# Attention: the coefficients of a head computed by Pool next to its combination

## The edit

The sum, the reciprocal and the product with the gates move from DVE's `coefficients`, which goes, into POOL's `finish_head`. The reciprocal becomes a power with exponent -1, read from a third column of `eps`. POOL waits for DVE's gathered outputs of the head (`o_ready`) instead of the coefficients. Each step still waits for the one before it.

```diff
@@ -69,7 +69,7 @@
         ident = sh["ident"]
         ident_bf = sb("ident_bf", [P, P], BF16)
         causal_bf = sb("causal_bf", [P, P], BF16)
-        eps = sb("eps", [P, 2])
+        eps = sb("eps", [P, 3])
         gates = sb("gates", [P, B * H, 2])
         gtmp = sb("gtmp", [P, B * H])
         gtmp2 = sb("gtmp2", [P, B * H])
@@ -235,6 +235,7 @@
             pool.wait_ge(consts_ready, 3)
             pool.tensor_copy(ident_bf[:, :], ident[:, :]).then_inc(consts_ready, 1)
             pool.wait_ge(pads_ready, PADS)
+            pool.wait_ge(gate_chain, 6)
 
             def split_qk(n):
                 pool.wait_ge(qk_loaded, 32 * (n + 1))
@@ -275,6 +276,15 @@
 
             def finish_head(h):
                 n, a = h // 2, h % 2
+                pool.wait_ge(o_ready, NT * (h + 1))
+                pool.tensor_tensor(den[:, :, :], o_sb[a][:, :, D::DV],
+                                   bass.AP(eps, 0, [[3, P], [0, NT], [1, 2]]), ALU.add).then_inc(fin_chain, 1)
+                pool.wait_ge(fin_chain, 2 * h + 1)
+                pool.tensor_tensor(rden[:, :, :], den[:, :, :],
+                                   bass.AP(eps, 2, [[3, P], [0, NT], [0, 2]]), ALU.pow).then_inc(fin_chain, 1)
+                pool.wait_ge(fin_chain, 2 * h + 2)
+                pool.tensor_tensor(coef[a][:, :, :], rden[:, :, :], gates[:, h:h + 1, :].to_broadcast([P, NT, 2]),
+                                   ALU.mult).then_inc(coef_ready, 1)
                 pool.wait_ge(coef_ready, h + 1)
                 if h > 0:
                     pool.wait_ge(x_ready, h)
@@ -447,6 +457,7 @@
         def _(dve):
             dve.memset(eps[:, 0:1], 1e-9).then_inc(gate_chain, 1)
             dve.memset(eps[:, 1:2], 1e-6).then_inc(gate_chain, 1)
+            dve.memset(eps[:, 2:3], -1.0).then_inc(gate_chain, 1)
             for i in range(2):
                 dve.memset(o_sb[i][TAIL:P, FULL, :], 1.0).then_inc(pads_ready, 1)
                 dve.memset(v_hl[i][:, :, :, 0, D].bitcast(F32), 1.0).then_inc(pads_ready, 1)
@@ -458,11 +469,11 @@
                 dve.memset(probs[i][:, S:W], 0.0).then_inc(pads_ready, 1)
             dve.wait_ge(gate_exp, 1)
             dve.tensor_scalar(gtmp2[:, :], gtmp2[:, :], 1.0, None, ALU.add).then_inc(gate_chain, 1)
-            dve.wait_ge(gate_chain, 3)
+            dve.wait_ge(gate_chain, 4)
             dve.reciprocal(gates[:, :, 1], gtmp2[:, :]).then_inc(gate_chain, 1)
-            dve.wait_ge(gate_chain, 4)
+            dve.wait_ge(gate_chain, 5)
             dve.tensor_scalar(gates[:, :, 0], gates[:, :, 1], -1.0, 1.0, ALU.mult, ALU.add).then_inc(gate_chain, 1)
-            dve.wait_ge(gate_chain, 5)
+            dve.wait_ge(gate_chain, 6)
 
             def phi_sum(n):
                 dve.wait_ge(phi_exp, n + 1)
@@ -503,19 +514,6 @@
                                       "p (m x) -> p m x", m=2)[:, :, 0:2 * DV].rearrange("p m (t c) -> p m c t", t=2),
                                   AX.X, ALU.add).then_inc(o_ready, 1)
 
-            def coefficients(h):
-                a = h % 2
-                dve.wait_ge(o_ready, NT * (h + 1))
-                dve.tensor_tensor(den[:, :, :], o_sb[a][:, :, D::DV],
-                                  bass.AP(eps, 0, [[2, P], [0, NT], [1, 2]]), ALU.add).then_inc(fin_chain, 1)
-                dve.wait_ge(fin_chain, 2 * h + 1)
-                dve.reciprocal(rden[:, :, :], den[:, :, :]).then_inc(fin_chain, 1)
-                dve.wait_ge(fin_chain, 2 * h + 2)
-                if h >= 2:
-                    dve.wait_ge(parts_done, 2 * (h - 1))
-                dve.tensor_tensor(coef[a][:, :, :], rden[:, :, :], gates[:, h:h + 1, :].to_broadcast([P, NT, 2]),
-                                  ALU.mult).then_inc(coef_ready, 1)
-
             phi_sum(0)
             for g in range(STEPS + 6):
                 if g < STEPS:
@@ -524,8 +522,6 @@
                     low_probs(g - 3)
                 if 0 <= g - 5 < STEPS:
                     gather_out(g - 5)
-                if g >= 10 and g % NT == 0:
-                    coefficients(g // NT - 2)
                 if g % (2 * NT) == 4 and g // (2 * NT) + 1 < PAIRS:
                     phi_sum(g // (2 * NT) + 1)
```

## The program it belongs to

```python
def _attn_ref(q, k, v, M_prev, z_prev, beta):      # B, H, S, D = 4, 8, 576, 64
    scores = scale * q @ k.T                        # causal mask, minus the row's maximum
    a = np.exp(scores)
    a /= a.sum(-1, keepdims=True) + 1e-09
    local = np.matmul(a, v)
    q_p = phi(q)                                    # elu(q) + 1
    mem_ret = np.einsum('bhsd,bhde->bhse', q_p, M_prev)
    mem_norm = np.einsum('bhsd,bhd->bhs', q_p, z_prev)[..., None] + 1e-06
    mem_out = mem_ret / mem_norm
    g = 1.0 / (1.0 + np.exp(-beta))[None, :, None, None]
    return (g * mem_out + (1 - g) * local).astype(np.float32)
```

## The kernel as it stood

| | us |
|---|---|
| median of 3 runs | 1393.14 |
| lowest and highest | 1392.11, 1397.37 |
| profiled execution, its own time | 1396.2 |
| span of its profile | 1394.5 |
| POOL busy in the span | 577.0 |
| DVE busy in the span | 855.1 |
| PE busy in the span | 1160.1 |

### One profiled run, no edit

One profiled execution on the slowest core, in us unless ns is written; L12 is line 12 of the kernel. 1 busy time (PEld: TensorE's weight loads), 2 busy tenths in 40 slices (PEclk: granted clock), 3 DMA queues, 4 the chain that ended last, 5 costly groups with the idle time before them and its releaser, 6 DMA issues. The chain is left out here.

```text
span 1394.5 us, 21917 instructions
## 1 busy us (share of the span) xinstructions
PE 1160.1 (83%) x6132; PEld 946.9 (68%) x6132; DVE 855.1 (61%) x1614; ACT 548.9 (39%) x1096; POOL 577.0 (41%) x595
## 2 busy tenths in 40 slices
PE   2988888898799999999999999287777766777775
PEld 2877777777588888888888887165555555565554
DVE  2678777776423333333333332478888889888885
ACT  2556655563312111121111111255455545555453
POOL 5688887883100000010001000265565556655563
PEclk9999999998899999999999999599999999999998
DMA  6878898772300000000000003220302604401300
GB/s 132 200 202 206 219 234 222 198 196 69 118 16 16 16 16 31 15 15 15 31 15 15 15 16 121 96 82 31 136 31 77 206 23 151 149 23 49 118 20 1
DMA packets 66939, 123.43 MB, mean 89 GB/s; under 512 B 9946, under 2 KB 21506, under 8 KB 66886
## 3 DMA queue, kind: packets, MB, share of 16 engines
q1 hardware_dynamic: 62278, 111.27, 28.2%
q0 software_dynamic: 4608, 11.51, 2.8%
HBM read 70.60 MB, written 16.23 MB: 62 GB/s over the span
## 5 line engine op out<-in xcount | busy, mean ns | idle before, releaser
L1455 DVE TENSOR_TENSOR wL<-w_sb,wH 128x512 fp32r<-128x512 f32 x250 | 278.3, 1144 | 29.0 <-ACT wH L1336 25.6
L1225 POOL TENSOR_TENSOR wL<-w_sb,wH 128x512 fp32r<-128x512 f32 x150 | 210.1, 1426 | 36.5 <-ACT wH L1336 36.0
L740 POOL DMA_INDIRECT idlist<-ids,pos x18 | 18.9, 1048 | 448.7 <-DVE pos L980 448.7
L925 DVE TENSOR_TENSOR gs<-pg,sig 128x512 f32<-128x512 f32 x54 | 37.3, 691 | 243.7 <-ACT sig L863 243.7
L1336 ACT ACTIVATE wH<-w_sb 128x512 fp32r x300 | 166.4, 619 | 36.3 <-issue 20.8
L1275 PE MATMUL ph<-wH,cxH 128*128 128x512 f32 x200 | 85.7, 429 | 74.5 <-DVE wL L1455 69.9
L1275 PE MATMUL pyc<-wH,hH 128*128 128x512 f32 x200 | 92.1, 460 | 55.9 <-DVE hL L1471 55.9
L863 ACT ACTIVATE sig<-pg 128x512 f32<-128x512 f32 x54 | 32.3, 598 | 248.1 <-PE pv L777 248.1
L367 PE MATMUL heads_out<-v_hl,pTH 128*128 128x208 f32 x480 | 129.3, 300 | 0.0
L369 PE MATMUL heads_out<-v_hl,pTL 128*128 128x208 f32 x480 | 123.0, 288 | 0.0
L1275 PEld LDWEIGHTS ph<-wH,cxH 128*128 128x128 f32 x200 | 38.0, 190 | 102.2 <-DVE wL L1455 89.9
(11 more groups left out here) (187 smaller groups left out, 3049.3 us busy)
## 6 DMA issues: line engine op xcount, KB each, us to landing
w_sb<-w SPq DMA_DIRECT2D x64, 512.0 KB, 4.1
kH_st<-kH SPq DMA_DIRECT2D x64, 144.0 KB, 2.7
kL_st<-kL SPq DMA_DIRECT2D x64, 144.0 KB, 3.1
gv_raw<-gv_chunks SPq DMA_DIRECT2D x12, 512.0 KB, 5.6
v_raw<-v_pairs SPq DMA_DIRECT2D x16, 320.0 KB, 4.1
y_mid<-yr SPq DMA_DIRECT2D x18, 264.0 KB, 2.1
q_raw<-q_pairs SPq DMA_DIRECT2D x16, 288.0 KB, 3.7
k_raw<-k_pairs SPq DMA_DIRECT2D x16, 288.0 KB, 5.1
```

What stands on the lines that cost most here:

```text
L1225: pool.tensor_tensor(wL[:, half, i, :], raw(slot, half, i), wH[:, half, i, :].bitcast(F32), ALU.subtract).then_inc(w_low_pool, 1)
L1455: dve.tensor_tensor(wL[:, half, i, :], raw(slot, half, i), wH[:, half, i, :].bitcast(F32), ALU.subtract).then_inc(w_low_dve, 1)
```

## A guess before measuring

Pool was taken to pace the attention: 2.6 us a head added against 1.5 us of room, 1.1 us over, 35 us over 32 heads, of which 32 counted, giving 1425 us, range 1386 to 1475 us.

## Timing with the edit

Change in run time: +2.5%.

| | before | changed |
|---|---|---|
| median, us | 1392.62 (4 runs) | 1427.85 (4 runs) |
| lowest and highest, us | 1389.47, 1397.37 | 1424.68, 1430.01 |
| ratio to before | | 1.0251 [1.0227, 1.0276] |
| span of the profiled execution, us | 1394.5 | 1424.3 |
| last addition of the combination starts at, us | 350.7 | 382.8 |

The changed kernel is 2.5% slower, 35 us by the medians and 29.8 us between the two profiled executions. The profiles show all of it in the attention: the last head is combined 32.1 us later, and what follows does not take longer. (The attention ends at 350.7 us before, later than the roughly 300 us stated above; the window of 60 to 300 us lies inside it.)

The account below looks back on a forecast made before the run.

Parts of the forecast that it names:

- the roughly 300 us stated above: The change acts only in the attention, about the first 300 us; the stages behind it keep their times.
- The sum: On Pool: 2.6 us a head, 1.1 us more than its room; 35 us over 32 heads, 32 counted, 1425 us.
- its largest term: The power on Pool, taken as about 2 us of the 2.6 us a head.
- Pool then paces the loop: In the attention, Pool's 1.1 us a head over its room sets the pace; next pair's splits queue behind the combination.
- The relieved vector engine gives nothing back while Pool paces: In the attention, over 0.95 us a head removed from the vector engine gains nothing while Pool paces.
- The relief can reach only some of it: TensorE idles on the low parts about 0.9 us a head; the vector engine's relief recovers only some of that.
- the case of a cheap power: Strongest other side: power nearly as cheap for ten elements as one; TensorE regains 0.25 us a head, 1385 us.
- Pool still fits: With a cheap power, about 1.2 us for the three operations fits Pool's 1.5 us idle time a head; 1385 us.

Follow-up runs that it names:

- the kernel with one-input forms: The kernel before, with DVE's sum and product each written as two one-input tensor_scalar operations instead of one two-input operation: 1406.37 us, ratio 1.0105.

## Afterwards

### Why the prediction was right, and where its reasons were not

**Main cause, shown.** Each head's coefficients take 2.6 us on POOL, of which the power is 1.97 us. POOL had 1.5 us of idle time a head; it ran out, and POOL is full in the attention. It was busy 199 of 240 us before and 230 us after, the rest being turn-around between its own operations, and a pair of heads takes 22.2 us instead of 19.8 us. With a multiplication in the power's place the kernel took 1387 us instead of 1428 us; with a power of five elements instead of ten, 1409 us.

**The sum, right, its largest term by luck.** The prediction took a power of 2 us, found 1.1 us a head too much for POOL, and forecast 32 to 35 us more, 1425 us. The power took 1.965 us, and the result is 35 us. Per pair: twice 2.6 us added less 3.0 us of idle time is 2.2 us, and 2.4 us were measured. The room of 1.5 us was read from the profile, but the 2 us were a guess between two bounds, a fixed price (0.57 us) and one by the element (3.8 us), and that it came within 2% was luck. The runs settled it: about 0.4 us fixed and 0.155 us for each element.

**"Pool then paces the loop", right, but not the whole.** The path was the one named: the splits of the next pair come late, and PE waits 33.4 us in 240 for the stacked k where it waited 2.3 us. But 11 of the 35 us came back with no operation taken off POOL: 1417 us with POOL's operations in another order, and 1417 us as well with PE made to wait at the start of a pair for the six transfers that its first head needs, and not for all twelve. In the middle pairs POOL's time still paces. With the split wait they took 22.1 us, 1.1 us less over all twelve, and the rest of the gain lies at both ends of the attention. With the other order they took 21.6 us, and POOL's busy time a pair fell as much, from 21.3 to 20.7 us (an estimate: its busy share of 240 us times the period), its cast of k from 1045 to 667 ns. At the ends the length of the way from POOL's split to PE costs time besides, and the sum, which counted 32 heads alike but for 3 us, did not have it.

**"The relieved vector engine gives nothing back while Pool paces", right.** With DVE doing its old work besides, unread, the changed kernel took 1424 us, within 4 us of 1428 us and not slower.

**"The relief can reach only some of it", too small.** The prediction bounded the relief by PE's idle time on the low parts, 0.9 us a head, counted 0.25 us of it, and gave the case of a cheap power 1385 us. With the coefficients left out on both engines the kernel took 1366 us, 28.6 us less than before, 0.9 us a head. PE's idle time is not where most of it came from. By an estimate from the rows (busy share of 240 us times the period) PE was busy 17.6 us a pair before and 16.4 us without the coefficients, and idle 2.2 and 1.5 us: 1.2 of the 1.9 us saved are a shorter busy time for the same 135 products a pair, which goes with a higher granted clock, 1.00 and 0.99 instead of 0.96 and 0.95. What the operations held up on the way, the row maxima behind them in DVE's order or the combination on POOL, no run parts.

**"Pool still fits" would have made it faster, not so simply.** A chain that fits (0.85 us a head, with the multiplication) gave 1387 us, a gain of 7 us of those 28.6. Idle time on POOL was not free, since the splits of the next pair stand behind each combination in its order. PE reached six of twelve pairs before their stacked q and k had landed, stood for up to 3 us, and ran at a lower clock after it: 0.69 in the 5 us behind one such stop. When PE was made to wait only for the six transfers that a head needs, the same kernel took 1374 us. Moving only the product shows it again: 1402 us, slower than before, and 1379 us with the split wait. The split wait alone on the kernel before gave 1386 us, 6 us less, so most of what it gave in these two kernels (11 to 14 us and 23 us) comes from a wait that the moved work had made.

**What stays open.** With the gate weights' split moved from POOL to DVE the changed kernel took 1423 us, where 24 us less than 1428 us had been expected. POOL had room again (busy 216 of 240 us), and PE stood 28.8 us for the stacked k, in six of the pairs; whether the split wait would bring the time back was not run. Why the splits come late in every second pair is not shown, nor how much of a long pair is the stop and how much the lower clock.

### What to carry to other kernels

Before work moves to an engine with idle time, add up that engine's time per period with the moved operations at their price there, and ask what stands behind them in its program order: here 5.3 us went into 3.0 us of room, and even with 1.7 us, which fitted, PE stood 16 us in 240 for the next pair's operands. Price an operation at its real width, since a power on POOL that costs 0.57 us for one element costs 1.97 us for ten. Where a shift of work gives nothing, look for a wait that asks for more than its reader needs: moving the product alone cost 0.5% while PE waited for all twelve transfers, and gained 0.5% (1379 us against 1386 us) once it waited for each head's six in both kernels.

### What the runs showed of the hardware that was not expected

- A power on POOL cost 566, 1179 and 1965 ns for 1, 5 and 10 float32 elements per partition, where a multiplication of ten cost 206 ns.
- DVE's small sums and products on SBUF waited for POOL's running operation, with one input or two: 0.16 to 0.17 us for a two-input one alone, up to 1.30 us behind a subtraction of POOL. One of the two-input ones ran in 0.15 us beside a subtraction all the same. The reciprocal was never held (0.22 us always, eleven times beside POOL's subtraction in the kernel with one-input forms), nor were the reductions out of PSUM (0.41 to 0.43 us). POOL pays too: when DVE took over the subtraction of 128x1024, POOL's cast of phi took 1.66 us where it started during that subtraction and 0.66 us otherwise.
- In the changed kernel PE stood 6.46 us for the stacked k, and the granted clock was 0.50 in the stretch of 5 us that began 1.5 us later. With the multiplication it was 0.69 in the stretch after a stop of 2.74 us. A shorter stop did it too: in the kernel before, PE waited 1.26 us for the low parts until 77.19 us, and was busy throughout the next 5 us at 0.66. The kernel without coefficients, and the one with only the product moved and the wait split, had 1.00 and 0.99.
